# An attention and two gated feed-forward layers on one core: new instruction order in the first 25 slots, first bias rows copied inside SBUF, and the split of w1 moved from VectorE and GpSimd to ScalarE and VectorE

### What does this kernel compute?

```python
batch, n_heads, seq, head_dim = 4, 8, 576, 64              # 32 heads, 2304 tokens
scores = scale * q @ k.T
cum = np.cumsum(np.maximum(s, 0.0), axis=-1)
bias = -(cum[:, :, :, None] - cum[:, :, None, :])
scores = np.where(causal, -1e9, scores + np.minimum(bias, 0.0))
attn = softmax(scores)                                      # row max, exp, sum + 1e-9
x = (attn @ v) as (2304, 512)
x = np.maximum(np.maximum(x @ w1, x @ w2), x @ w3) @ w_out  # d_ff 768
return (x @ w_a * (x @ w_b)) @ w_out2                       # d_ff 1536
```

### What does the change do?

1. **Start.** The rows of cumulative sums become six per head: two rows of one, the sum times 8 in two parts, two rows of minus one. VectorE makes two of them, GpSimd sets the constants, once for all heads. A DMA takes rows 0 to 3 into one operand and rows 2 to 5 into the other. For jobs 0 and 1 these DMAs read cum_row in SBUF; the store to DRAM comes behind them in SP's queue. VectorE no longer fills the constant rows of qk_st; it clears buffer 1 after the first split. GpSimd fills the row of ones.
2. **w1.** The high part of a piece is copied by ScalarE and the low part subtracted by VectorE, both at the end of the slot's list.
3. **Lone slots.** TensorE transposes first, then scores of tile 2, output, scores of job n + 1. ScalarE takes lower(n + 1) behind pt_hi; VectorE takes the splits behind pt_lo.
4. **Half-density slots** get a function of their own, sparse_slot, with another order on ScalarE, VectorE and TensorE.

The dense slots keep their order.

```diff
+            for x in range(2):
+                sp.wait_ge(st_init, x + 1)
+                load_bias(x, cum_row[x:x + 1, :, :].bitcast(F32))
             sp.dma_start(cum_dram, cum_row[:, :, :].bitcast(F32)).then_inc(cum_stored, 16)
             sp.wait_ge(cum_stored, 16)
-            load_bias(0, cum_dram[head(0)])
-            load_bias(1, cum_dram[head(1)])
...
+            nc.gpsimd.memset(cum_row[:, 0:2, :].bitcast(F32), 1.0).then_inc(const_rows, 1)
+            nc.gpsimd.memset(cum_row[:, 4:6, :].bitcast(F32), -1.0).then_inc(const_rows, 1)
...
-            for b in range(2):
-                nc.vector.memset(qk_st[b][0:4, 2:4, :].bitcast(F32), 1.0).then_inc(st_init, 1)
...
+            def sparse_slot(n):                      # TensorE
+                m = n - 1
+                share(n, 0)
+                transposes(m, 0)
+                scores(n, 2)
+                if tile_count(m) == QT:
+                    transposes(m, 1)
+                if tile_count(n) == QT:
+                    scores(n, 3)
+                share(n, 1)
+                if tile_count(m) == QT:
+                    transposes(m, 2)
+                transposes(m, tile_count(m) - 2)
+                if tile_count(n) == QT:
+                    scores(n, 4)
+                transposes(m, tile_count(m) - 1)
+                share(n, 2)
+                output(m)
+                scores(n + 1, 0)
+                scores(n + 1, 1)
...
+            def w1_hi_copy(piece):                   # ScalarE
+                act.wait_ge(w1_loaded[piece % 2], 16 * (piece // 2 + 1))
+                nc.scalar.activation(w1_hi[:, piece * PIECE:(piece + 1) * PIECE], w1_raw[piece % 2][:, :], ACT.Copy
+                                     ).then_inc(w1_hi_done, 1)
...
+            def w1_lo_sub(piece):                    # VectorE
+                dve.wait_ge(w1_hi_done, piece + 1)
+                cols = slice(piece * PIECE, (piece + 1) * PIECE)
+                nc.vector.tensor_tensor(w1_lo[:, cols], w1_raw[piece % 2][:, :], w1_hi[:, cols].bitcast(F32),
+                                        ALU.subtract).then_inc(w1_lo_done, 1)
```

More of the change, by code:

```diff
@@ L559, in alone_slot @@
                         x_hi(ahead_of(n), kc)
-                if live(m):
-                    for k in range(len(tiles(m))):
-                        pt_hi_copy(m, k)
-                exp(n, 2)
+                for piece in W1_PIECES.get(n, []):
+                    w1_hi_copy(piece)
+            def sparse_slot(n):
+                m = n - 1
+                c = place(n)[0]
+                rows, downs, rest, ahead = rows_of(n), downs_of(n), rest_of(n), ahead_of(n)
+                if pending_row(n) is not None:
+                    h_hi_copy(*pending_row(n))
+                other_half(m - 1)
+                exp(n, 0)
+                exp(n, 1)
+                if rest is not None:
+                    x_hi(rest, KC - 1)
+                elif rows:
+                    m_copy(c, rows[0])
+                pt_hi_copy(m, 0)
+                if tile_count(m) == QT:
+                    pt_hi_copy(m, 1)
+                lower(n + 1)
+                exp(n, 2)
+                exp(n, 3)
+                if rest is not None:
+                    m_copy(c, rows[0])
+                for k in range(tile_count(m) - (3 if tile_count(m) == QT else 2), tile_count(m)):
+                    pt_hi_copy(m, k)
+                exp(n, 4)
+                for piece in W1_PIECES.get(n, []):
+                    w1_hi_copy(piece)
+                if ahead is not None:
+                    for kc in range(KC - 1 if rest_of(n + 1) is not None else KC):
+                        x_hi(ahead, kc)
+                if downs:
+                    for j in (0, 1) if downs[0] == 0 else (2, 3):
+                        y_copy(c, j)
             def slot(n):
@@ L793, in alone_slot, with sparse_slot @@
                         x_lo(ahead_of(n), kc)
-                if live(m):
-                    for k in range(len(tiles(m))):
-                        pt_lo_sub(m, k)
-                reciprocal(n)
+                for piece in W1_PIECES.get(n, []):
+                    w1_lo_sub(piece)
+            def sparse_slot(n):
+                m = n - 1
+                c = place(n)[0]
+                rows, rest, ahead = rows_of(n), rest_of(n), ahead_of(n)
+                neg_scores(n, 0)
+                neg_scores(n, 1)
+                x_add(m - 1)
+                if pending_row(n) is not None:
+                    h_lo_sub(*pending_row(n))
+                pt_lo_sub(m, 0)
+                neg_scores(n, 2)
+                if rest is not None:
+                    x_lo(rest, KC - 1)
+                if tile_count(m) == QT:
+                    pt_lo_sub(m, 1)
+                neg_scores(n, 3)
+                split_q(n + 1)
+                if rows:
+                    max_1(c, rows[0])
+                split_k(n + 1)
+                if tile_count(m) == QT:
+                    pt_lo_sub(m, 2)
+                neg_scores(n, 4)
+                for k in range(tile_count(m) - 2, tile_count(m)):
+                    pt_lo_sub(m, k)
+                reciprocal(n)
+                if rows:
+                    max_2(c, rows[0])
+                for piece in W1_PIECES.get(n, []):
+                    w1_lo_sub(piece)
+                if ahead is not None:
+                    for kc in range(KC - 1 if rest_of(n + 1) is not None else KC):
+                        x_lo(ahead, kc)
             def slot(n):
```

150 lines of the change are left out of this document (71 added, 79 removed).

### What did one profiled run look like?

The page is one execution under the profiler, slowest core; times in us unless marked ns, Lnnn a source line. Parts: engine busy times, 40 slices in busy tenths (PEclk is TensorE's granted clock), DMA queues, the critical chain, the costliest instruction groups (busy, mean ns, idle before and its releaser), DMA issues.

```text
span 1026.3 us, 15198 instructions
## 1 busy us (share of the span) xinstructions
PE 949.7 (93%) x5776; PEld 864.0 (84%) x5776; DVE 475.4 (46%) x1059; ACT 393.9 (38%) x896; POOL 221.6 (22%) x306
## 2 busy tenths in 40 slices
PE   2568878888999999999999999999999999999998
PEld 1457777778999999999999988888888888888898
DVE  6787767666776667766324334231113112111211
ACT  3544556556656556654322333221112112111211
POOL 4567854443333423442000000000000000000000
PEclk9998999999999999999999999999999999999999
DMA  3354422112212112110003232120002000100100
GB/s 92 104 161 131 134 67 81 54 60 61 86 61 60 59 58 82 39 57 2 26 25 131 85 111 92 57 82 1 1 1 82 1 1 1 61 1 1 42 1 21
DMA packets 28920, 58.28 MB, mean 57 GB/s; under 512 B 3024, under 2 KB 15360, under 8 KB 28816
## 3 DMA queue, kind: packets, MB, share of 16 engines
q1 hardware_dynamic: 28848, 57.32, 17.6%
HBM read 47.57 MB, written 9.73 MB: 56 GB/s over the span
## 4 chain that ended last, share of the span: by engine, by line
PE 87%; issue 5%; DVE 3%; DMA 1%; ACT 1%; POOL 1%; SPq 0%; ACTq 0%; POOLq 0%; DVEq 0%
PE bank L1047 29%; PE bank L946 21%; PE bank L1062 14%; PE bank L965 7%; PE bank L898 6%; PE bank L928 6%; PE bank L914 4%; DVE soft L723 1%; DMA w_raw<-in_w 1%; DVE qk_st L690 1%; ACT qk_st L495 1%; POOL w_lo L460 0%; POOL soft L454 0%; DVE qk_st L696 0%; DVE pt_lo L732 0%
## 5 line engine op out<-in xcount | busy, mean ns | idle before, releaser
L857 DVE TENSOR_TENSOR g_raw<-bank,a_sb 128x512 f32<-128x512 f32 (+1 forms) x60 | 38.3, 638 | 298.5 <-PE bank L1047 298.5
L946 PE MATMUL bank<-xs_hi,w_hi 128*128 128x256 f32 (+1 forms) x576 | 174.3, 303 | 0.7 <-ACT h_raw L543 0.7
L946 PE MATMUL bank<-xs_hi,w_lo 128*128 128x256 f32 (+1 forms) x576 | 171.3, 297 | 0.0
L946 PE MATMUL bank<-xs_lo,w_hi 128*128 128x256 f32 (+1 forms) x576 | 171.3, 297 | 0.0
L454 POOL TENSOR_SCALAR soft<-soft,rden 128x576 f32<-128x576 f32 (+4 forms) x160 | 93.0, 599 | 257.2 <-DVE rden L709 257.2
L898 PE MATMUL bank<-qk_st 128*128 128x256 f32 (+4 forms) x384 | 97.8, 367 | 45.6 <-DVE neg_max L723 16.5
L1047 PE MATMUL bank<-y_lo,w2b_hi 128*128 128x512 f32 (+1 forms) x360 | 132.5, 368 | 0.0
L1047 PE MATMUL bank<-y_hi,w2b_hi 128*128 128x512 f32 (+1 forms) x360 | 132.5, 368 | 0.0
L1047 PE MATMUL bank<-y_hi,w2b_lo 128*128 128x512 f32 (+1 forms) x360 | 132.5, 368 | 0.0
L504 ACT ACTIVATE soft<-soft,neg_max 64x576 f32<-64x576 f32 (+4 forms) x160 | 96.1, 601 | 78.3 <-DVE neg_max L723 77.2
L723 DVE CUSTOM_DVE_ANT_0 soft<-bank,causal 64x576 f32<-64x576 f32 (+4 forms) x160 | 86.5, 540 | 59.9 <-PE bank L898 58.5
(11 more groups left out here) (81 smaller groups left out, 1855.3 us busy)
## 6 DMA issues: line engine op xcount, KB each, us to landing
qk_raw<-in_qk SPq DMA_DIRECT2D x32, 576.0 KB, 3.8
w_raw<-in_w SPq DMA_DIRECT2D x40, 384.0 KB, 3.3
v_raw<-in_v SPq DMA_DIRECT2D x32, 160.0 KB, 2.2
y_raw<-y_dram SPq DMA_DIRECT2D x4, 1024.0 KB, 5.5
outT<-o_stage SPq DMA_DIRECT2D x16, 256.0 KB, 2.1
qk_raw<-in_qk SPq DMA_DIRECT2D x8, 256.0 KB, 3.1
y_dram<-m_tmp SPq DMA_DIRECT2D x8, 160.0 KB, 1.8
y_dram<-h_raw SPq DMA_DIRECT2D x8, 160.0 KB, 1.8
```

Source lines behind the costliest of these rows:

```text
L946: ins = nc.tensor.matmul(up_ps[g][:, 0:width1(c)], up1_w(w, f, g, kc), x[:, kc, 0:width1(c)], start=(kc == 0 and at == 0), stop=(kc == KC ...
```

### How fast was the old version?

| | |
|---|---|
| three runs | 1028.49, 1030.07, 1030.66 us, median 1030.07 |
| the profiled execution | 1028.12 us, span of its instructions 1026.3 us, mean granted TensorE clock 0.995 |
| busy in the span | TensorE 949.7 us, weight loads 864.0, VectorE 475.4, ScalarE 393.9, GpSimd 221.6 |
| TensorE's waits, whole span | output L928 24.8 us in 17 places ("issue"), scores L898 for neg_max 16.5 in 19, for the bias DMA 15.1 once, for split_k 14.0 in 8 |

### Did it help?

The edit saved 4.4% of the run time.

The changed kernel takes 985.64 us (median of 4 runs, 985.47 to 985.76) against 1030.37 us (4 runs, 1028.49 to 1032.96) on the same chip: ratio 0.9564, 95% interval 0.9543 to 0.9585. The prediction was 991. The profiled execution took 985.47 us, 1.8 more than its span, so 42.6 of the 44.7 us lie between the spans of the two profiled executions; the rest is how far each median lies above its profiled run (2.25 us before, 0.17 after).

The account below looks back on a forecast made before the run. Before slot 25 a ring of waits between engines, not a full engine, was taken as the bound; from there TensorE. Terms -4.1 - 3.8 - 3.1 - 8.0 - 3.9 - 12.3 - 4.0 = -39.2 gave 991 us, range 983 to 999.

Parts of the forecast that it names:

- The ring of waits: Slots 15 to 24: engines wait on each other in a circle; reordering shortens it, -3.9, -12.3 and -4.0 us.
- Slots 9 to 14: Slots with two w1 pieces: 7.4 + 1.9 low parts + 0.6 pt_hi + 0.6 GpSimd lock, 10.5 us each; stage -8.0.
- The 7.4: Slot 12: VectorE's 9.13 us busy less about 1.7 for the two high copies of w1.
- the Trainium skill's rule: Two-SBUF-input VectorE instructions and GpSimd share a port pair by exclusive lock; 0.6 us per slot for new low parts.
- Slots 2 to 8: Slots 2 and 4 save -3.8 us together and slot 8 -3.1, mainly from w1's move; other lone slots keep their length.
- the new lone order: Lone slots: pt_hi ahead of lower and transposes ahead of scores only turn the ring; lengths stay.
- The start: Before slot 2: first maximum at 8.7 us, 7.1 earlier; slot 2 near 17.0 us, so -4.1 arrives.
- Half given back: Rival, chance 0.22: slots 9 to 24 each keep 1.1 us of waits behind ScalarE's in-order list; 1009 us.
- TensorE the bound everywhere: Rival, chance 0.09: slots 17 to 24 at 10.5 us, 9 to 16 at 8.4; 974 us.
- GpSimd's lock through its multiplications: Rival, chance 0.07: GpSimd holds VectorE's subtractions throughout, 1.8 us more per w1 slot in seven slots; 1004 us.
- No change: Rival, chance 0.02: the earlier arrival uncovers a wait in the dense part.
- The slower rival: Rival, chance 0.05: TensorE's granted clock falls to the low level, doubling slots; at six slots +17, 1045 us.

Follow-up runs that it names:

- dve_old: The changed kernel, but VectorE alone runs slots 18 to 22 in its old order: 998.3 us.
- act_old: The changed kernel, but ScalarE alone runs slots 18 to 22 in its old order: 989.8 us.
- pe_old: The changed kernel, but TensorE alone runs slots 18 to 22 in its old order, last tile's transposes behind the third matmul group: 988.1 us.
- w1_only: The kernel before, with only w1's high parts moved to ScalarE and low parts to VectorE, at the end of a slot's list: 1015.02 us.
- undo_w1: The changed kernel, but w1's split back in its old places, high copies on VectorE and low parts on GpSimd: 1001.83 us.
- qk2_first: The changed kernel, but q and k of job 2 are loaded ahead of the second bias pair and the store: 984.11 us.
- undo_sparse: The changed kernel, but slots 9 to 24 in the old order on ScalarE, VectorE and TensorE, w1 still moved: 1018.41 us.

### Why was the prediction right, and where its sizes were off?

**The ring of waits** (slots 15 to 24) was right in mechanism and in size. Slot 19: predicted 9.27 + 1.5 + 0.4 = 11.2, measured 9.03 + 1.6 + 0.4 and 0.3 of handoffs = 11.33. dve_old shows that VectorE's order carries it, act_old and pe_old that the others are needed. pe_old prices an edit that the prediction left without a price, the last transposes' new place: 2.6 us in five slots.

**Slots 9 to 14** were the step that was mis-sized: 10.5 per slot, measured 9.5. The sum was 7.4 + 1.9 + 0.6 + 0.6. The 7.4 was taken from a busy time that held a lock: in slot 12 of before, split_k ran beside GpSimd's subtractions.
```profile
105.14 0.65 DVE L763 TENSOR_TENSOR h_lo<-h_raw,h_hi 128x256 fp32r<-128x256 f32 x1 [0.49 <-ACT h_hi L538]
...
109.93 1.61 DVE L696 TENSOR_TENSOR qk_st<-qk_raw,qk_st 64x576 fp32r<-64x576 f32 x1
```
(VectorE's timeline, slot 12 of before.) It takes 0.76 alone, so 0.85 of the 7.4 went with GpSimd's work. Worked through again: 9.13 - 1.68 for the two copies (0.87 + 0.81) - 0.85 + 0.70 (h_lo, from 0.65 to 1.35) + 2.13 for the low parts = 9.43, measured 9.40. The locks that remain are 0.9 on h_lo and 0.2 on the low parts (2.13 against 1.91), more than my 0.6; the 0.6 for pt_hi is not there, since VectorE comes to pt_lo late enough. That the Trainium skill's rule was known and used for the price of the new low parts, but not on the 7.4, is the error.

**The two halves need each other there.** w1 moved with the old order: 69.15. The new order with w1 where it was: 68.87. Together: 58.19. Alone they save 3.1 and 3.4 us, together 14.1. In the old order VectorE stands 2.5 us of a slot for pt_hi, so a shorter list fills with waiting; with the old w1 its list is up to 11 us long, so fewer waits have nowhere to go.

Part of the 14.1 is likely clock, and it lies in slots 9 and 10: they take 26.6 us before and 23.0 (w1_only), 22.5 (undo_w1) and 20.2 (after), and the clock was at 0.91 and 0.89 in them before. In slots 11 to 14 before takes 45.6, w1_only 46.2 and undo_w1 46.3 us, so there each part alone saves nothing, and together they save 7.7 (38.0 after). Those 7.7 don't need the clock. Of the kernels with one part or none, each has a slot at 1.00 that is as long as its others: 11.66 (slot 14 of before), 11.26 (slot 11 of w1_only), 11.58 (slot 12 of undo_w1), against 9.4 to 9.6 after. Slots of 11.3 us at 0.88 to 0.97 stand beside them, so some dips cost nothing there, while slot 13 of w1_only at 0.91 took 12.37. How much of slots 9 and 10 was clock, no run separates.

**Slots 2 to 8** came out as summed (-7.6 for -6.9), from two errors: the move of w1 saves 9.5 (w1_only), and the new lone order, which I held for free, costs 1.9. With the old order slots 3 and 5 take 3.33 and 3.41 us, with the new one 4.18.

**The start** was right in kind, that SP's queue holds back the load of job 2 (qk2_first), and too good by 2.5 us at slot 2. Slot 0 came 1.2 us late. 0.4 of it lies ahead of SP's first issue (6.47 for 6.1): s_pos runs 1.12 us rather than 0.44 (below), while s itself is there at 2.63, 0.4 earlier than taken. Most of the rest is the load: an SBUF source keeps SP 0.76 and 0.64 us for an issue where DRAM took 0.3; from the second one's issue at 7.28 to the first scores at 9.19 are 1.9 us, for 1.21 taken. Then the store goes out at 10.16 instead of 8.8, since the next pair waits for a fill on VectorE (L810, to 8.91), and takes 3.55 instead of 2.72 us with six rows for four. The load of job 2 lands at 16.91 where I had 14.7. (The three GpSimd fills of the prediction sum to 3.4 us, not 3.6; the last ended at 3.44.)

**The total** owes something to luck. Slots 9 to 14 gave 6.1 us more than summed and slot 2's start 2.5 less, which leaves 3.4 with the small terms; and of the 5 us between forecast and result 1.8 are the median's distance from the profiled run, 1.95 taken over from before, 0.17 measured.

**Rivals.** Half given back: no, waits for pt_hi are 0.4 in slot 19. TensorE the bound everywhere: near it in slots 23 and 24 (21.53 of 21.92 busy), less so before (64.57 of 68.59 in slots 17 to 22). GpSimd's lock through its multiplications: no; w_lo takes 0.92 to 1.36 us in all 16. No change: no, the dense part is as long as before. The slower rival did not come, but clock dips of its kind do: the slot with one in undo_sparse is 4.3 us longer than in w1_only.

### What carries over to other kernels?

Where two limits lie side by side (a list that fills the slot, and a ring of waits as long), an edit of one of them looks nearly worthless alone: here 3.1 and 3.4 us alone and 14.1 together in slots 9 to 14; in slots 11 to 14 nothing alone and 7.7 together. Before a busy time goes into a sum, look at each instruction in it against the same shape elsewhere: 0.85 us of VectorE's "work" was a lock that left with GpSimd's. At the start of a kernel, write down SP's queue in order; a transfer saved there moves the wait to the next entry (the load of job 2, then its bias rows), and each entry has to be moved for the gain to arrive.

### What was unexpected of the hardware?

- Issuing a DMA with one source partition in SBUF held SyncE for 0.57 to 0.76 us, the same kind of rows from DRAM 0.22 to 0.34 in the kernel before and the changed one, save one issue of 0.73.
- The clock can differ between kernels whose stretch before looks alike: slot 8 takes 9.37 us in undo_sparse and 9.36 in the changed kernel; yet slot 9 then ran at the low level for some 10 us in the one and at 1.00 in the other. In undo_sparse TensorE had stood for 1.93 us just before, in the changed kernel for 0.51:
```profile
58.65 1.05 PE L971 MATMUL bank<-qk_st 128*128 128x256 f32 x4 [1.93 <-DVE neg_max L766]
```
```profile
58.03 0.80 PE L960 MATMUL bank<-qk_st 128*128 128x256 f32 x4 [0.51 <-DVE neg_max L754]
```
Waits as long passed without a dip elsewhere (1.9 us in slot 12 of undo_sparse, at 1.00). What decides it stays open.
- The granted clock of a row can read 1.00 where the matmuls run at the low level's pace: at the start of the changed kernel's first feed-forward group (54.77 to 56.47) 256-column matmuls start 0.21 us apart, the spacing seen at 0.50, and from 58.68 on 0.12 us; both windows show 1.00.
- s_pos, a VectorE pass over 32x576 with one input, took 1.12 us where before had 0.44. A GpSimd fill runs beside it; timeline of VectorE, then of GpSimd:
```profile
2.63 1.12 DVE L705 TENSOR_SCALAR x_raw<-x_raw 32x576 f32<-32x576 f32 x1 [0.52 <-DMA x_raw<-in_s]
```
```profile
2.39 1.05 POOL L434 MEMSET cum_row<- 32x1152 f32 x1
```
The fill ends at 3.44, s_pos 0.31 later. That looks like the lock of the subtractions, with an instruction that has only one input in SBUF; no run tried it without the fill, and that it now writes where it reads is another difference.
